# The folded gate's low part moved ahead of a piece's remainder, and a second product's slice moved out of the last group

### Which function is being tuned?

```python
for t in range(S):                       # attention; state is D x D for each batch and head
    cur = u * k[t] outer v[t]
    y[t] = r[t] @ (state + cur)
    state = w[t][:, None] * state + k[t] outer v[t]
h = x @ w_in                             # 3072 x 384 by 384 x 2048
g = h * tanh(softplus(h))
x2 = g @ w_out                           # 2048 x 384
logits = x2 @ w_gate                     # 384 x 8; each expert takes the 384 best tokens left
out[mask] = relu(x2[mask] @ w1[e]) @ w2[e]   # for each of 8 experts, 384-1024-384
```

### What was edited?

Two places are edited. In slot 6 of turn 1 VectorE computes the folded gate's low part before `split_piece(7)` and not after it. For the last expert, `Y5` becomes a unit of its own again; only `Y6` and `Y7` are summed row tile by row tile behind the last wait.

```diff
                     last.then_inc(s["hh"], 1)
-                elif p == E - 1 and f in (F2T - 3, F2T - 2):
+                elif p == E - 1 and f == F2T - 2:
                     pass
                 elif p == E - 1 and f == F2T - 1:
                     pe.wait_ge(s["hhi"], F2T * E)
                     pe.wait_ge(s["hlo"], F2T * E)
                     for m in range(MT):
-                        for g in range(F2T - 3, F2T):
+                        for g in range(F2T - 2, F2T):
...
                 elif slot == 6:
                     copied(1, 6)
                     sum_x(4)
-                    split_piece(7)
                     dve.wait_ge(s["foldhi"], 1)
                     V.scalar_tensor_tensor(wout_lo[:, :, DM:DE],
                                            ab[0][:, 0:FT * E].rearrange("p (f e) -> p f e", e=E), SW_GATE,
                                            wout_hi[:, :, DM:DE], ALU.mult, ALU.subtract).then_inc(s["foldlo"], 1)
+                    split_piece(7)
```

### Where does the old version spend its time?

How to read it: one execution, slowest core, us unless ns; L and a number is a source line. 1 busy time by engine, 2 the same in 40 slices (tenths; PEclk the granted TensorE clock), 3 DMA queues, 4 the chain that set the end, 5 groups by cost and what they waited for, 6 DMA issues and landing times.

```text
span 794.1 us, 17262 instructions
## 1 busy us (share of the span) xinstructions
PE 764.5 (96%) x6864; PEld 573.2 (72%) x6864; DVE 631.3 (80%) x1081; ACT 425.1 (54%) x703; POOL 292.2 (37%) x244
## 2 busy tenths in 40 slices
PE   8899899999999999999999999977999999999994
PEld 8799678787878787878787877645566565666662
DVE  8998999989998999998999985876776776766220
ACT  2497849595968595968596879410121221222221
POOL 4335462626272627272726260011221231222311
PEclk9999999999999999999999999995999999999998
DMA  9951257373646463656464347123423424415500
GB/s 309 387 201 52 90 203 276 124 270 128 236 164 247 138 235 141 233 192 211 155 220 152 133 154 248 44 73 138 179 98 134 190 66 184 190 46 203 219 31 31
DMA packets 47792, 133.50 MB, mean 168 GB/s; under 512 B 5344, under 2 KB 19808, under 8 KB 45664
## 3 DMA queue, kind: packets, MB, share of 16 engines
q1 hardware_dynamic: 38880, 93.07, 33.4%
q0 software_dynamic: 5376, 34.61, 11.7%
q10 hardware_dynamic: 3456, 4.72, 1.7%
HBM read 97.78 MB, written 34.60 MB: 167 GB/s over the span
## 4 chain that ended last, share of the span: by engine, by line
PE 74%; DVE 10%; issue 2%; ACT 1%; another core or an unknown queue 0%; POOL 0%; ACTq 0%; DVEq 0%
PE bank L425 71%; DVE cmp L1415 2%; PE bank L749 1%; DVE g_lo L1515 1%; DVE t_sb L1118 1%; PE bank L450 1%; PE bank L511 1%; ACT t_sb L826 1%; DVE t_sb L1494 1%; DVE inv L1037 0%; DVE t_sb L1487 0%; DVE t_sb L1490 0%; DVE cum L1028 0%; DVE thr L1432 0%
## 5 line engine op out<-in xcount | busy, mean ns | idle before, releaser
L425 PE MATMUL bank<-x_hi,win_hi 128*128 128x256 f16 (+1 forms) x606 | 159.9, 267 | 0.7 <-DVE x_lo L1100 0.7
L425 PE MATMUL bank<-x_hi,win_lo 128*128 128x256 f16 (+1 forms) x606 | 159.9, 267 | 0.0
L425 PE MATMUL bank<-x_lo,win_hi 128*128 128x256 f16 (+1 forms) x606 | 159.9, 267 | 0.0
L1646 POOL TENSOR_TENSOR g_lo<-t_sb,g_hi 128x512 f16<-128x512 f32 x88 | 123.3, 1428 | 54.3 <-ACT g_hi L826 45.8
L425 PE MATMUL bank<-wout_hi,g_hi 128*128 128x392 f16 (+1 forms) x416 | 129.0, 317 | 1.6 <-DVE wout_lo L1208 1.6
L425 PE MATMUL bank<-wout_lo,g_hi 128*128 128x392 f16 (+1 forms) x416 | 128.8, 316 | 0.0
L425 PE MATMUL bank<-wout_hi,g_lo 128*128 128x392 f16 (+1 forms) x416 | 128.7, 316 | 0.0
L826 ACT ACTIVATE g_lo<-bank 128x384 f16<-128x384 f32 x64 | 31.4, 490 | 143.6 <-PE bank L425 129.1
L1629 POOL TENSOR_TENSOR dv<-v_tok,dot 128x384 f32<-128x384 f32 x24 | 29.0, 1210 | 174.4 <-DVE dot L1067 174.4
L826 ACT ACTIVATE g_hi<-t_sb 128x512 f16<-128x512 f32 x96 | 57.3, 624 | 57.8 <-PE bank L425 53.2
L1118 DVE TENSOR_TENSOR t_sb<-t_sb,h_sb 128x512 f32<-128x512 f32 x96 | 86.5, 947 | 0.5
(11 more groups left out here) (184 smaller groups left out, 1598.2 us busy)
## 6 DMA issues: line engine op xcount, KB each, us to landing
stage<-in_moe_w SPq DMA_DIRECT2D x22, 768.0 KB, 6.4
w_split<-stage SPq DMA_DIRECT2D x22, 768.0 KB, 4.5
fold_w<-in_moe_w SPq DMA_DIRECT2D x10, 768.0 KB, 9.2
w_split<-fold_w SPq DMA_DIRECT2D x10, 768.0 KB, 7.9
wt<-in_w_turned SPq DMA_DIRECT2D x24, 258.0 KB, 2.9
kt<-in_k_turned SPq DMA_DIRECT2D x24, 256.0 KB, 2.6
rt<-in_r_turned SPq DMA_DIRECT2D x24, 256.0 KB, 2.7
r_tok<-in_r SPq DMA_DIRECT2D x24, 192.0 KB, 6.0
```

Of the source, the lines that this page charges most:

```text
L425: return nc.tensor.matmul(*a, **k)
L1646: G.tensor_tensor(g_lo[:, j * GW:(j + 1) * GW], t_sb[:, j * GW:(j + 1) * GW], g_hi[:, j * GW:(j + 1) * GW], ALU.subtract).then_inc(s["glo" ...
```

### How long did it take before?

| | before |
|---|---|
| median of 3 runs | 794.81 us |
| lowest to highest | 794.68 to 795.75 us |
| time of the profiled execution | 795.84 us |
| its span in the trace | 794.1 us |
| PE (TensorE matmul) busy | 764.5 us, 96% |
| DVE (VectorE) busy | 631.3 us, 80% |
| ACT (ScalarE) busy | 425.1 us, 54% |
| POOL (GpSimd) busy | 292.2 us, 37% |

### What did the forecast say?

With TensorE busy 96% of the span, only its idle time in two places and the tail behind its last matmul could be won. 0.7 + 0.55 = 1.25 us gave 793.55 us, range 792.8 to 794.5 us.

### Did it help?

The edit hardly moved the run time (-0.19%).

| | before | after |
|---|---|---|
| median of 20 runs each | 795.47 us | 794.22 us |
| lowest run | 794.68 us | 792.85 us |
| time of the profiled execution | 795.84 us | 794.65 us |
| its span in the trace | 794.1 us | 792.8 us |

The ratio of after to before is 0.9981, with a 95% interval of 0.9974 to 0.9988: 1.5 us less (1 - 0.9981, times 795.47), between 0.95 and 2.07 us. The two medians themselves stand 1.25 us apart, inside the same interval. That is a gain clear of noise; its middle lies just inside the 0.2% line (1.59 us), its interval reaches over it.

A forecast was written before the change was run, and what follows sets the result against it.

The forecast's parts named there:

- The 1.62 us for which TensorE waits ahead of the first sums of turn 1: Turn 1: with the fold's low part moved ahead, ending about 1.67 us earlier, TensorE's 1.62 us wait nearly vanishes.
- Most of it is given back: Turn 1: the next x_tok needs GpSimd's dv, landing at about 102.4 us behind three remainders of g that ScalarE releases.
- VectorE, which waits 1.33 us for TensorE ahead of the attention's masks, can use all of that: Turn 1: VectorE can use 1.33 us of the earlier low part, its own wait at 94.67 us.
- The first two gating products run ahead of GpSimd: Turn 1: less overlap, dv some 0.4 us earlier, x_tok and both engines behind it 0.7 us earlier (0.3 to 1.3).
- After that TensorE has hardly a gap, so it lasts: Behind turn 1's x_tok: TensorE has hardly a gap, so the 0.7 us gain lasts.
- The end gives 0.55 us: Last expert: first row tile ready 0.3 us earlier, scatters nearly 1.3 us apart, last scatter at 785.25 and not 785.80 us.
- The way to a slower kernel, more contention in turn 1: Turn 1: reordered overlap stretches VectorE's and GpSimd's contended work, x_tok's wait outgrows the end's gain: 795.6 us; chance of slower 0.05.

### Why the prediction came out right, and which of its steps did not

The names used here: `x_tok` is VectorE's sum (128x384) that ends the attention of a chunk; one starts right ahead of the reordered work and the next 18.22 us later in the kernel before. It needs `dv`, a product that GpSimd makes behind three remainders of g (128x512). The piece's remainder is `split_piece(7)`, a VectorE instruction of 1.75 us; `ruk` is a GpSimd multiplication (128x384), 1.00 us when undisturbed, that starts beside it. The gating products are VectorE's multiplications of 128x512, five of which stand ahead of the second `x_tok`. `H7` is the last slice of the hidden layer, nine matmuls; a scatter is GpSimd's write of one row tile of the result.

The forecast was 793.55 us, a gain of 1.25 us made of 0.7 us in turn 1 and 0.55 us at the end, just under the 0.2% bound of 1.59 us. Measured were 794.22 us and a ratio of 0.9981 (0.9974 to 0.9988), a gain of 1.5 us. The main cause is two gains that lie behind each other: 0.77 us at the end, in every kernel that had that half of the change, and in turn 1 0.35 us in the profiled execution of after, 0.99 us in kernels where VectorE's remainder was served first. The sum is 1.1 or 1.8 us; the measured 1.5 lies between, and its interval of 0.95 to 2.07 us holds both. These sizes come from traces. The times alone don't separate the halves: with turn 1 changed alone the ratio was 0.9995 (0.9980 to 1.0010), with the end changed alone 0.9996 (0.9984 to 1.0007). The time is also 0.67 us above the forecast one because the kernel before measured 795.47 us in these runs and not the 794.81 us from which the forecast set out.

- *The 1.62 us for which TensorE waits ahead of the first sums of turn 1, until the fold's low part is there, vanish.* They did; in after 0.62 us of idle time stand ahead of the attention's scores instead.
- *Most of it is given back, because the next x_tok waits for GpSimd's dv.* Right, and shown for the executions in which the remainder went first: with the multiplication that makes `dv` put one slot earlier, the distance between the two `x_tok` sums fell to 16.11 us, against 17.23 us without it and with the same outcome of the contention, and the ratio was 0.9960 (0.9947 to 0.9972). In both, `x_tok` starts 0.1 us behind the end of `dv`, as it does in after. Before, and where a wait forced `ruk` to go first, `dv` was ready 0.47 us ahead of `x_tok`, and VectorE's own products held it.
- *VectorE, which waits 1.33 us for TensorE ahead of the attention's masks, can use all of that.* This step missed in the profiled execution of after. The fold's low part, now ahead, pushes the piece's remainder from 0.46 to 0.66 us behind the `x_tok` sum, and so on top of the start of a GpSimd multiplication that used to begin 0.18 us behind it. There GpSimd was served first (its `ruk` kept its 1.00 us), the remainder took 2.59 and not 1.75 us, and of the 1.33 us VectorE kept about 0.56 (its masks began 9.46 us behind the `x_tok` sum, 10.02 us before). With turn 1 changed alone the remainder took 1.75 us and the masks began 8.67 us behind: there VectorE used the whole 1.33 us.
- *The first two gating products run ahead of GpSimd, so that dv is done some 0.4 us earlier, and x_tok comes 0.7 us earlier.* The mechanism is right where the remainder is served first: with turn 1 changed alone, the five products took 5.01 and not 6.61 us, `dv` ended 0.6 us earlier and `x_tok` came 0.99 us earlier. There `dv` is the mis-sized term, 0.6 and not 0.4 us. In after, where GpSimd was first, `dv` was not earlier at all and `x_tok` gained 0.35 us. So 0.7 lies by luck at the mean of two outcomes that the forecast did not tell apart. That the order of the two decides was shown by forcing it with one more wait: the distance between the two `x_tok` was 17.23 us with the remainder first and 17.82 us with GpSimd first, a gain of 0.99 and 0.40 us, of which 0.97 and 0.39 us were kept to the last `x_tok` of the first stage. With GpSimd forced to be first the products took 6.61 us and held `x_tok`, although `dv` was done 0.40 us earlier than before.
- *After that TensorE has hardly a gap, so it lasts.* It did: 0.35 us at the next `x_tok`, 0.33 us at the last one of the first stage, 360 us later.
- *The end gives 0.55 us.* Right in kind, too small: from the first matmul of `H7` to the start of the last scatter it took 8.24 us before and 7.47 us after, 0.77 us less, and 7.47 us too with the end changed alone. The mis-sized term is when the first row tile is ready. The forecast let the last eighteen matmuls (those of `Y6` and `Y7`) start 0.2 us later than the 27 of `Y5` to `Y7` had, by setting nine matmuls of 1.5 us against TensorE's idle time of 1.26 us. But matmul starts count: the 27 began 2.89 us behind the first matmul of `H7` before (780.45 - 777.56), and the eighteen begin after 1.46 us of `H7` (778.50 - 777.04) and nine more of the same kind, about 2.9 us: hardly later. In the trace nine matmuls end 1.63 us behind their first start while the next can start 1.46 us behind it, and the idle time is counted from that end. So the first scatter came 0.46 us earlier and not 0.3 (4.92 us behind `H7`, before 5.38), and the last one by 0.77 us, its spacing of 1.28 us being as estimated (nearly 1.3).
- *The way to a slower kernel, more contention in turn 1*, was real in part: in the profiled execution of after it cost 0.6 us of the gain (17.87 for 17.23 us), but did not turn it.

What stays open: whether executions of after go now one way and now the other, and how often. One trace of after and two of kernels with the same instructions up to there were taken; in the one GpSimd was first, in the two VectorE. The two were other programs, so that chance from one execution to the next is likely but not shown, and that the 1.5 us are a mixture of both outcomes was not tested.

### What carries over to other kernels?

Before an instruction is moved ahead of a long one, look at what the long one then starts beside: here a shift of 0.2 us put it within hundredths of a microsecond of another engine's start, and which of the two was served first decided 0.6 us. When a wait is removed, ask at once which wait ends last next; here the cheap change was to give GpSimd's `dv` its turn one slot earlier, and it brought 1.1 us more. A delay that takes two engines apart at one place can bring them together at another: holding GpSimd's `ruk` back by 2.9 us cost 1.67 us, in the one execution measured. Small gains are better read as distances between two events of one trace, where the instructions between them agree: here the distance between the two `x_tok` and that from `H7` to the last scatter repeated within 0.02 us, while the median of the unchanged kernel was 795.47, 796.20 and 796.15 us in three sets of runs.

### What did the runs show of the hardware?

Where VectorE's remainder (128x1536, both inputs in SBUF) and GpSimd's `ruk` (128x384, from SBUF) overlapped, one kept its own duration and the other did nearly all of its work behind it. Before, `ruk` took 2.43 us and ended 0.86 us behind the end of the remainder; undisturbed it takes 1.00 us. After, the remainder took 2.59 us, and its end was 1.62 us behind the end of `ruk`; undisturbed it takes 1.75 us. The Trainium skill, page "SBUF — State Buffer", section "SBUF: two separate sides", says of a VectorE instruction with two inputs in SBUF and a GpSimd instruction that reads SBUF that whichever starts first gets the shared pair of ports for its whole instruction and the other is fully blocked. The two stretched durations come near to it, each 0.13 or 0.14 us shorter than by a full block. The start times of the rows do not tell who goes first when they are this close: GpSimd's row started 0.03 us earlier where it was served first, but also 0.01 us (85.30 against 85.31, turn 1 changed alone) and 0.02 us earlier (84.76 against 84.78, `dv` one slot earlier) where VectorE was.

The second stage adds about a microsecond up or down that the change does not make. From the last `x_tok` of the first stage to `H7` it took 314.70 us before and 314.80 us after, but 315.66 us in the kernel in which a wait put the remainder first and 313.80 us in that in which a wait put `ruk` first; these two have the same instructions there. The stretches of the trace (the stretch and its length, busy time of TensorE, weight loads, VectorE, ScalarE and GpSimd with their counts, granted clock, share of DMA, GB/s), with the remainder first and then with `ruk` first:

```profile
550.00:560.00 10.00, 9.50 (x62) 5.23 (x61) 7.20 (x26) 2.37 (x6) 2.02 (x2) 0.60 0.35 125
560.00:600.00 40.00, 39.73 (x410) 24.14 (x408) 29.84 (x92) 7.59 (x17) 7.76 (x8) 1.00 0.40 154
```

```profile
550.00:560.00 10.00, 9.50 (x71) 5.79 (x70) 8.54 (x29) 2.95 (x6) 2.02 (x2) 0.72 0.30 102
560.00:600.00 40.00, 39.73 (x411) 24.17 (x410) 29.64 (x92) 7.42 (x16) 7.78 (x8) 1.00 0.42 162
```

TensorE's granted clock fell to its lower level (0.5, 1.2 GHz) between 530 and 540 us, where TensorE was busy 6.09 and 6.20 of the 10 us with short products (mean granted clock 0.71 and 0.75), and stayed there from 540 to 550 us (6.85 and 7.23 us busy, 0.50 in both). It is back at 2.4 GHz at another moment in each trace: 0.60 against 0.72 in the ten microseconds shown first, with TensorE busy 9.50 us of them, means 8.0 against 5.6 us at the lower level. A wait of TensorE at about 546 us also differed, 2.19 against 1.49 us. These two are seen beside the difference of 1.9 us; that they make all of it was not tested.
